# Attention and MLP kernel: PSUM banks dealt out anew, reciprocal guess in PSUM, three up banks

**Profile.** The page is one execution under the profiler, slowest core; times in us unless marked ns, Lnnn a source line. Parts: engine busy times, 40 slices in busy tenths (PEclk is TensorE's granted clock), DMA queues, the critical chain, the costliest instruction groups (busy, mean ns, idle before and its releaser), DMA issues.

```text
span 661.9 us, 8747 instructions
## 1 busy us (share of the span) xinstructions
PE 637.5 (96%) x3230; PEld 527.5 (80%) x3230; DVE 401.7 (61%) x744; ACT 320.5 (48%) x581; POOL 188.6 (28%) x201
## 2 busy tenths in 40 slices
PE   9889998999999999999999999999999999999998
PEld 7767777877667888888888888888888888888886
DVE  4555555499999999998899885444432222232222
ACT  6556666565666777776777643222222222222222
POOL 8986881023342000000000247887400000000000
PEclk9899999999999999999999999999999999999999
DMA  6435533001111000000000013333000000010001
GB/s 196 118 125 152 157 109 96 17 17 47 48 34 48 1 1 0 2 0 1 0 1 2 16 49 99 93 96 95 1 32 33 0 1 1 0 65 0 1 0 65
DMA packets 27739, 30.08 MB, mean 45 GB/s; under 512 B 14640, under 2 KB 15152, under 8 KB 27696
## 3 DMA queue, kind: packets, MB, share of 16 engines
q1 hardware_dynamic: 27696, 29.52, 14.7%
HBM read 26.36 MB, written 3.15 MB: 45 GB/s over the span
## 4 chain that ended last, share of the span: by engine, by line
PE 85%; DVE 13%; issue 1%; ACT 0%
PE ps L537 34%; PE ps L577 20%; PE ps L555 15%; PE ps L480 6%; PE ps L435 4%; PE ps L456 4%; DVE g_lo L899 3%; DVE qs L833 2%; DVE pv L858 1%; DVE pv L843 1%; DVE qs L854 1%; DVE qs L851 1%; PE ps L418 1%; DVE pv L841 1%; PE ps L507 1%; DVE p_sb L823 1%
## 5 line engine op out<-in xcount | busy, mean ns | idle before, releaser
L537 PE MATMUL ps<-x_hi,wi_hi 128*128 128x512 f32 x384 | 150.0, 391 | 0.0
L537 PE MATMUL ps<-x_hi,wi_lo 128*128 128x512 f32 x384 | 150.0, 391 | 0.0
L537 PE MATMUL ps<-x_lo,wi_hi 128*128 128x512 f32 x384 | 149.4, 389 | 0.0
L924 DVE TENSOR_TENSOR g_lo<-pv,g_hi 128x512 fp32r<-128x512 f32 x48 | 35.3, 735 | 172.3 <-ACT g_hi L751 172.3
L555 PE MATMUL ps<-g_hi,wo 128*128 128x512 f32 x384 | 127.7, 393 | 6.1 <-DVE g_lo L899 6.1
L751 ACT ACTIVATE g_hi<-pv 128x512 fp32r<-128x512 f32 x48 | 30.4, 633 | 198.5 <-PE ps L577 190.7
L577 PE MATMUL ps<-wo,g_hi 128*128 128x512 f32 x384 | 126.0, 390 | 0.0
L555 PEld LDWEIGHTS ps<-g_hi,wo 128*128 128x128 f32 x384 | 72.1, 188 | 25.9 <-POOL wo L401 10.9
L537 PEld LDWEIGHTS ps<-x_lo,wi_hi 128*128 128x128 f32 x384 | 72.5, 189 | 15.3
L537 PEld LDWEIGHTS ps<-x_hi,wi_lo 128*128 128x128 f32 x384 | 72.1, 188 | 15.1
L577 PEld LDWEIGHTS ps<-wo,g_hi 128*128 128x128 f32 x384 | 72.1, 188 | 14.9
(11 more groups left out here) (80 smaller groups left out, 945.0 us busy)
## 6 DMA issues: line engine op xcount, KB each, us to landing
raw<-in_w_in_dram SPq DMA_DIRECT2D x32, 256.0 KB, 3.0
raw<-in_w_out_dram SPq DMA_DIRECT2D x32, 256.0 KB, 2.6
v_sb<-in_v_t_dram SPq DMA_DIRECT2D x12, 256.0 KB, 3.3
out_dram<-raw SPq DMA_DIRECT2D x12, 256.0 KB, 2.3
k_raw<-in_k_f_dram SPq DMA_DIRECT2D x11, 264.0 KB, 4.8
q_raw<-in_q_f_dram SPq DMA_DIRECT2D x11, 256.0 KB, 4.9
k_raw<-in_k_f_dram SPq DMA_DIRECT2D x2, 132.0 KB, 2.4
q_raw<-in_q_f_dram SPq DMA_DIRECT2D x2, 128.0 KB, 2.5
```

Source lines behind the costliest of these rows:

```text
L537: last = nc.tensor.matmul(ps[:, bank, :], wt[:, f, w], xt[:, d, t], start=(k == 0), stop=(k == 3 * KT - 1))
L924: nc.vector.tensor_tensor(g_lo[:, n % 2, :], pv[:, n % 2, :], fl(g_hi[:, n % 2, :]), ALU.subtract).then_inc(glo2_done, 1)
```

**Starting point.**

| | us |
|---|---|
| time, median of 3 (lowest, highest) | 664.29 (664.14, 664.45) |
| the profiled execution, own time | 663.67 |
| the profiled execution, span | 661.9 |
| TensorE matmul busy | 637.5 (96% of the span) |
| VectorE busy | 401.7 (61%) |
| ScalarE busy | 320.5 (48%) |
| GpSimd busy | 188.6 (28%) |
| chain that ended last | TensorE 85%, VectorE 13% |

**Reference program.**

```python
def _attn_ref(q, k, v, n_sink, window):
    scores = (1 / np.sqrt(D)) * np.matmul(q, k.transpose(0, 1, 3, 2))
    rel = pos[:, None] - pos[None, :]
    keep = (pos[None, :] < n_sink) | ((rel >= 0) & (rel < window))
    scores = np.where(keep, scores, -1000000000.0)
    a = np.exp(scores - np.max(scores, axis=-1, keepdims=True))
    a = a / (np.sum(a, axis=-1, keepdims=True) + 1e-09)
    return np.matmul(a, v)

def _moe_ref(x, w_in, w_out, a, b):
    h = x @ w_in
    P = a[0] + a[1] * h + a[2] * h * h + a[3] * h * h * h
    Q = 1.0 + np.abs(b[0]) * np.abs(h) + np.abs(b[1]) * h * h
    return (P / (Q + 1e-6)) @ w_out

def _moe2_ref(x, w_in, w_out):
    h = np.maximum(x @ w_in, 0.0)
    return (h * h) @ w_out
```

**Change tried.** Attention: scores take three banks (5, 6, 7) in turn by head; transposes take three (0, 1, 4), and only 0 and 1 for the last ones. The scores of a pair wait for the mask of all but the last two heads before it. First MLP: the exponential that gives the first guess of the reciprocal is written to bank 4 instead of `qa`, for all tiles the same bank, and both steps of VectorE that read it read it there. Up results take three banks (5, 6, 7), three up products go ahead of the first down product, and down product n is followed by up product n + 3. The first tile's `head`, `make_q`, `make_p` and `finish_g` come one slot earlier. GpSimd starts splitting a `w_out` tile of the first MLP when `split_g` of a tile is done, where it waited for the down product of that tile.

```diff
@@ -118,11 +118,12 @@
         ps = ctx.enter_context(nc.psum_tensor("ps", [128, 8, 512], f32))
 
 
-        S_BANK, S_RING = 4, 2
-        T_BANK, T_RING = 0, 2
+        S_BANK, S_RING = 5, 3
+        T_BANKS, T_BANKS_LATE = (0, 1, 4), (0, 1)
         O_BANK, O_RING = 2, 2
 
-        H_BANK, H_RING = 4, 4
+        H_BANK, H_RING = 5, 3
+        R_BANK = 4
 
         q_in = [sem(f"q_in{i}") for i in range(LOADS)]
         k_in = [sem(f"k_in{i}") for i in range(LOADS)]
@@ -244,10 +245,22 @@
             if g == 2 and i - 1 in FAR:
                 t_order.append(("s", FAR.index(i - 1)))
 
+        T_PLACE, T_LAST = {}, {}
+        turn = 0
+        for kind, k in t_order:
+            banks = T_BANKS if kind == "p" and k < PAIRS_ALL - 3 or kind == "x" and k < NB - 3 or kind == "s" and k < len(FAR) - 1 else T_BANKS_LATE
+            bank = banks[turn % len(banks)]
+            turn += 1
+            T_PLACE[kind, k] = bank, T_LAST.get(bank)
+            T_LAST[bank] = kind, k
+
         def t_place(kind, k):
 
-            n = t_order.index((kind, k))
-            return T_BANK + n % T_RING, t_order[n - T_RING] if n >= T_RING else None
+            return T_PLACE[kind, k]
+
+        def s_bank(h):
+
+            return S_BANK + h % S_RING
 
 
         @block.sync
@@ -388,7 +401,7 @@
                 if m == 1 and f == FREE + 1:
                     pool.wait_ge(xa_lo, NB)
                 if m == 1 and f > FREE:
-                    pool.wait_ge(down1, f - FREE)
+                    pool.wait_ge(glo_done, f - FREE)
                 if m == 2:
                     pool.wait_ge(up1, NTILE - FT + f + 1)
                     paced(NTILE - H_RING + f - AHEAD)
@@ -426,24 +439,28 @@
                 if i > 0 and g == 0:
                     pe.wait_ge(k_split, i)
                     pe.wait_ge(q_split, i)
-                if p >= S_RING:
-                    pe.wait_ge(masked, 2 * (p - S_RING + 1))
+                if 2 * p + 1 >= S_RING:
+                    pe.wait_ge(masked, 2 * p + 2 - S_RING)
                 for n, (qq, kk) in enumerate(((q_hi, k_hi), (q_lo, k_hi), (q_hi, k_lo))):
                     for a in range(2):
                         rows = slice(D * a, D * (a + 1))
-                        bank = S_BANK + (2 * p + a) % (2 * S_RING)
+                        bank = s_bank(2 * p + a)
                         last = nc.tensor.matmul(ps[:, bank, 0:len(slots) * cols].rearrange("p (j k) -> p j k", k=cols),
                                                 qq[rows, i % QB, g, :], kk[rows, blocks, g, 0:cols], start=(n == 0), stop=(n == 2))
                 last.then_inc(scored, 1)
 
+            def t_read(kind, k):
+                if kind == "p":
+                    pe.wait_ge(pt_ready, k + 1)
+                elif kind == "s":
+                    pe.wait_ge(pst_ready, k + 1)
+                else:
+                    pe.wait_ge(xa_lo, k + 1)
+
             def t_bank(kind, k):
                 bank, before = t_place(kind, k)
-                if before and before[0] == "p":
-                    pe.wait_ge(pt_ready, before[1] + 1)
-                elif before and before[0] == "s":
-                    pe.wait_ge(pst_ready, before[1] + 1)
-                elif before:
-                    pe.wait_ge(xa_lo, before[1] + 1)
+                if before:
+                    t_read(*before)
                 return bank
 
             def turn_p(p):
@@ -517,7 +534,7 @@
                 if m == 0:
                     if n < H_RING:
                         pe.wait_ge(xa_lo, CH // BLK)
-                        pe.wait_ge(masked, 2 * (PAIRS_ALL - S_RING) + n + 1)
+                        pe.wait_ge(masked, max(h for h in range(2 * PAIRS_ALL) if s_bank(h) == bank) + 1)
                     else:
                         pe.wait_ge(p2_done, n - H_RING + 1)
                     if f == 0 and c > 0:
@@ -582,7 +599,7 @@
                 last.then_inc(down2, 1)
 
 
-            FIRST_UPS = [PAIRS_ALL + 1, PAIRS_ALL + 2, PAIRS_ALL + 4, PAIRS_ALL + 5]
+            FIRST_UPS = [PAIRS_ALL + 1, PAIRS_ALL + 2, PAIRS_ALL + 4]
             pe.wait_ge(idle_ready, 1)
             keep_busy(18, O_BANK)
             for s in range(SLOTS):
@@ -668,7 +685,11 @@
                 act.wait_ge(q_done, n + 1)
                 nc.scalar.activation(qa[:, u, :], qs[:, u, :], ACT.Ln, bias=q_one[:]).then_inc(ln_done, 1)
                 act.wait_ge(ln_done, n + 1)
-                nc.scalar.activation(qa[:, u, :], qa[:, u, :], ACT.Exp, scale=-1.0).then_inc(r0_done, 1)
+                if n == 0:
+                    act.wait_ge(pt_ready, T_LAST[R_BANK][1] + 1)
+                else:
+                    act.wait_ge(nr_b, n)
+                nc.scalar.activation(ps[:, R_BANK, :], qa[:, u, :], ACT.Exp, scale=-1.0).then_inc(r0_done, 1)
 
             for s in range(SLOTS):
                 i, g = divmod(s, PAIRS)
@@ -676,6 +697,8 @@
                     copy_turned(s - 3)
                 if s < PAIRS_ALL:
                     exp_pair(s)
+                if s == PAIRS_ALL + 2:
+                    head(0)
                 if g == 0 and i - 1 in FAR:
 
                     k, own = FAR.index(i - 1), window(i - 1)[2]
@@ -704,7 +727,6 @@
                     act.wait_ge(coef_in, 32)
                     nc.scalar.activation(cf[:, 4:6], coef[:, 4:6], ACT.Abs).then_inc(cf_ready, 1)
                 if s == PAIRS_ALL + 3:
-                    head(0)
                     invert(0)
                 if s == PAIRS_ALL + 4:
                     head(1)
@@ -821,7 +843,7 @@
                 for a in range(2):
                     h = 2 * g + a
                     nc.vector.tensor_tensor_reduce(out=p_sb[:, i % PB, h].rearrange("p j k -> p (j k)")[:, 0:n],
-                                                   in0=ps[:, S_BANK + (2 * p + a) % (2 * S_RING), 0:n],
+                                                   in0=ps[:, s_bank(2 * p + a), 0:n],
                                                    in1=mask[:, kind].rearrange("p j k -> p (j k)")[:, 0:n], scale=-SCALE, scalar=3.0e38,
                                                    op0=ALU.add, op1=ALU.min, accum_out=nmax[:, i % PB, h:h + 1]).then_inc(masked, 1)
 
@@ -848,10 +870,10 @@
                 u = n % 2
 
                 dve.wait_ge(r0_done, n + 1)
-                nc.vector.scalar_tensor_tensor(out=qs[:, u, :], in0=qs[:, u, :], scalar=Q_ONE, in1=qa[:, u, :],
+                nc.vector.scalar_tensor_tensor(out=qs[:, u, :], in0=qs[:, u, :], scalar=Q_ONE, in1=ps[:, R_BANK, :],
                                                op0=ALU.add, op1=ALU.mult).then_inc(nr_a, 1)
                 dve.wait_ge(nr_a, n + 1)
-                nc.vector.scalar_tensor_tensor(out=qs[:, u, :], in0=qs[:, u, :], scalar=2.0, in1=qa[:, u, :],
+                nc.vector.scalar_tensor_tensor(out=qs[:, u, :], in0=qs[:, u, :], scalar=2.0, in1=ps[:, R_BANK, :],
                                                op0=ALU.subtract, op1=ALU.mult).then_inc(nr_b, 1)
                 dve.wait_ge(nr_b, n + 1)
                 dve.wait_ge(p2_done, n + 1)
@@ -888,10 +910,10 @@
                 if s == 3 * PAIRS:
                     dve.wait_ge(coef_in, 32)
                     nc.vector.tensor_scalar(cf[:, 0:4], coef[:, 0:4], -1.0, None, ALU.mult).then_inc(cf_ready, 1)
-                if s == PAIRS_ALL + 3:
+                if s == PAIRS_ALL + 2:
                     make_q(0)
                     make_p(0)
-                if s == PAIRS_ALL + 4:
+                if s == PAIRS_ALL + 3:
                     finish_g(0)
 
             def split_g(n):
```

**Forecast.** The prediction took TensorE to bound almost the whole kernel, so only its waits could be won. It summed 664.3 - 10 - 9 + 2.6 + 4 to about 652 us, range 646 to 658 us.

**Outcome.** The kernel now needs 2.3% less time.

| | before | after |
|---|---|---|
| time, median of 4 (lowest, highest), us | 664.37 (664.14, 665.11) | 649.1 (647.5, 650.85) |
| ratio, 95% interval | | 0.9769 (0.974 to 0.9798) |
| the profiled execution, own time, us | 663.67 | 648.28 |
| the profiled execution, span, us | 661.9 | 646.6 |
| VectorE busy, us | 401.7 | 388.1 |

The account below looks back on a forecast made before the run.

Parts of the forecast that it names:

- The third transpose bank: Attention: a third bank puts the transposes' wait one slot later, after x_lo has ended; minus 10 of 10.8 us.
- The collision of GpSimd and VectorE: First MLP, 12 tiles: GpSimd's weight split started behind g_lo brings VectorE's tile from 6.21 to 4.89 us; minus 9 us.
- The gap before the first down product: First MLP's start: no fourth up product covers the last x_lo and first g_lo; plus 2.6 us of idle TensorE.
- Boundaries and weight splits with three up banks: Two chunk boundaries in the first MLP stall TensorE 1.2 us each, second MLP's weight splits perhaps 1.5 us; plus 4 us.
- The way to a slower kernel, 683 us: MLP tiles: collision stays, all 48 take 6.2 us, 35 more than before at 0.75 us each; chance of slower 0.06.

**Why the prediction was right, and which terms were off.**

The kernel became 15.3 us faster (664.4 to 649.1 us, ratio 0.9769); forecast were 652 us, 12.3 us less than before, with 646 to 658 as the range. The main cause of the gain is that TensorE, which is nearly the whole critical path, lost two kinds of waits: six of seven waits in attention for a transpose bank (10.8 us became 1.6 us), and the waits in twelve tiles of the first MLP, where VectorE and GpSimd had got in each other's way (the stretch from the first to the last down product went from 268.4 to 259.3 us). The forecast was the sum of four terms, minus 10, minus 9, plus 2.6 and plus 4 us; measured were minus 9.0, minus 9.1, plus 2.8 and none.

**The third transpose bank: right.** The forecast was minus 10 us, measured were minus 9.0 us up to the first down product (profiles with the same granted clock, 0.97, in the first 60 us). It said that with a third bank the transposes find `x_lo`, the low part of a finished row, already done. The attention banks alone, put into the kernel before, gave 654.65 us (ratio 0.9867). With transposes in two banks and all else changed, all seven waits came back, 10.8 us. The forecast was 1 us too high mainly because one wait stays: the last transposes have two banks again, to keep the third free.

**The collision of GpSimd and VectorE: right in cause and size, and now split in two.** The forecast read a `g_lo` (VectorE's last step of a tile, from two SBUF inputs) of 1.70 us against 0.69 us as an effect of GpSimd's split of the weights, and put 9 us on moving that split behind `g_lo`, over operations that read PSUM. Measured were 9.1 us. The new start alone, in the kernel before, took the stretch from 268.4 to 261.1 us (657.08 us in all); the guess in PSUM gives the other 1.9 us of the stretch, since without it the first step that reads the guess has two SBUF inputs and takes 1.40 us instead of 0.68 us while GpSimd subtracts. GpSimd started by the down product again, with all the rest of the change, and with TensorE kept at full clock, lost it all: 657.37 us and a stretch of 268.3 us. The guess in PSUM cannot help there, because what collides then is `make_q` and `g_lo`, whose inputs stay in SBUF. With the old start put back alone and TensorE's gap left bare, though, the kernel took only 651.06 us, where I had expected 658: a half clock behind the gap made the first down product 1.2 us longer, GpSimd started that much later, and no tile collided (stretch 260.9 us). The forecast did not know of this second way out of the collision.

**The gap before the first down product: right.** Forecast were plus 2.6 us of idle TensorE; measured was a wait of 2.72 us, and 2.8 us more from the last down product of the first MLP to the end, since no fourth up product covers the last `x_lo` and the first `g_lo`. Not forecast was its second price: in some executions TensorE's clock falls to 1.2 GHz behind the gap. With GpSimd's old start put back the granted clock from 125 to 135 us was 0.83 and the stretch of down products 1.6 us longer than in the profile of the changed kernel, where that clock was 1.00. The runs of the changed kernel spread from 647.5 us at a mean clock of 0.997 to 650.85 us at 0.992; with 20 idle matmuls in the gap the lowest mean clock of four runs was 0.997 and the longest run 648.53 us. How much of the spread is the gap's stays open, since kernels without it spread by 3 us as well.

**Boundaries and weight splits with three up banks: the term that was wrong.** Plus 4 us were forecast, as stalls where two chunks meet and where the second MLP's weights are split; the changed kernel has no such wait. The step that failed was the slack: the time that an up result may wait for its down product (10.9 us in the forecast, 10.7 in the trace, 209.26 to 219.98 us) less the way from `head` to the end of `g_lo`. I took 9.2 us for that way and added 2.7 us for a boundary. But the 9.2 us were read just behind a boundary, while VectorE was catching up at 4.89 us a tile, so they held part of the boundary's delay already. In the changed kernel the way is 8.55 us where VectorE is not behind (236.56 to 245.11 us), 9.2 us in the catching up (220.23 to 229.39 us), and 10.4 us for the tile behind the boundary itself (209.26 to 219.63 us). So the boundary adds 1.8 us and not 2.7: its four subtractions delay VectorE by 2.4 us, of which 0.6 us would have been idle. The tile's down product starts at 219.98 us: it fits by 0.35 us. Two more subtractions there, 1.2 us, made exactly two waits, 1.5 us in all. (By its own numbers the forecast's stall was 9.2 + 2.7 - 10.9 = 1.0 us each, not 1.2.) The splits of the second MLP's weights did not lengthen `g_lo` either: it stays at or below 0.694 us in all 48 tiles. This term is also why the time came out 3 us below the forecast; the 1 us that the attention part fell short took a quarter of it back.

**The way to a slower kernel, 683 us: mis-built.** It assumed that a collision that stays would cost 0.75 us in all 48 tiles. GpSimd splits `w_out` of the first MLP only during the first twelve, and with the collision back in full the kernel took 657.37 us, not 683. Without the 26 us for the other tiles its own sum is 664.3 - 10 + 2.6 = 656.9 us. Too few up banks can become a limit: with two of them the kernel took 904.57 us. There ScalarE's order (`head` of the next tile before `cast_g` of this one) ties each down product to the up product before it, 10.6 us a tile.

What stays open: four up banks with the guess in SBUF (647.23 us, ratio 0.9752, interval 0.973 to 0.9774) are not separated from the changed kernel (0.9769, 0.974 to 0.9798); the same with bank 4 given to the fourth up product (645.86 us, 0.9727, 0.9702 to 0.9752) is likely faster, but the intervals still touch. The guess in PSUM saves 1.9 us and costs the fourth up bank, whose loss opens the 2.7 us gap. In the profiles four up banks come out 1.5 us shorter (span 645.1 for 646.6 us); 0.6 us of that lies before the first down product, where the two should take equally long, and 0.9 us is the gap less what the guess saves. That `head`, `make_q`, `make_p` and `finish_g` of the first tile come one slot earlier was not tried alone.

**What to carry to other kernels.**

When an operation lasts longer in one stretch than in another, look at what GpSimd does then and at where the inputs lie: moving the start of GpSimd's work by one semaphore, onto operations that read PSUM, was worth 7.3 us here, with no work removed (the stretch of down products, 268.4 to 261.1 us). For the slack of a ring of buffers follow the order of instructions on each engine, not only the way of one tile, and take the durations from the state that the change will bring about; a way read while an engine catches up holds part of the delay that you are about to add. Undoing one part of a change can leave its effect in place when the overlap has two stable phases; hold the clock and the gaps equal before judging such a part.

**What the hardware showed that was not expected.**

- A gap of 2.7 us in TensorE's work was followed by a fall of the clock to 1.2 GHz in some executions and not in others. In the profile of the changed kernel with the guess in SBUF the granted clock from 125 to 135 us was 0.66, in that with the old start of GpSimd 0.83, in that of the changed kernel itself 1.00. In the filled kernels, whose gap held 20 idle matmuls, it was 1.00 in three of three.
- The overlap of GpSimd and VectorE locks into a phase. The same start by the down product gave 260.9 us for the stretch of down products when a half clock made the first of them 1.2 us longer, and 268.3 us when the gap was filled and the clock kept; the second figure is also the kernel before's (268.4 us).
